# Splitting, hashing and GpSimd's order in a fused attention and MoE kernel: two buffers for the parts of q and k, four bit-sum matmuls per head

## The edit

- `qk_hi` and `qk_lo` have two buffers, used by turns of the heads, and a semaphore for each. The split of head `i + 2` waits for bit sums and placement of head `i`, no longer of head `i + 1`.
- The projection's two parts lie side by side in one weight tile `p_both` (rows 0 to 31 the upper, 64 to 95 the lower part), so that one matmul over `qk_hi` makes both products; a second, with `p_up`, adds the product with `qk_lo`. That is four matmuls per head. The lower sums land in other partitions of the bank: ScalarE copies them with a minus sign to `minus_lo` (new, `lower_sums`), and VectorE's `bit` compares the upper sums with that copy in place of 0.
- `bit` moves from `j == 3` to `j == 4`, the code sums from `j == 4, 5` to `j == 5` and `j == 0` of the next head, and the first `mark` from `j == 4` to the end of `j == 5`. The marks are placed in four DMAs per head, two per half.
- GpSimd: the early weight split and the split of x come ahead of the addition of the attention output, and the scaling of x is apart from its split. The early weights load one pair later, w_raw's second buffer and the gain at head 4 in place of head 0.

```diff
...
@@ -153,12 +154,14 @@
         with ExitStack() as att:
             qk_raw = sb(att, "qk_raw", [P, 2, SEQ], F32)
             v_raw = sb(att, "v_raw", [P, 2, QT, DH], F32)
-            qk_hi = sb(att, "qk_hi", [P, SEQ], F32R)
-            qk_lo = sb(att, "qk_lo", [P, SEQ], F32R)
+            qk_hi = sb(att, "qk_hi", [P, 2, SEQ], F32R)
+            qk_lo = sb(att, "qk_lo", [P, 2, SEQ], F32R)
             marks = sb(att, "marks", [P, SEQ], F32R)
             bits = sb(att, "bits", [P, HALF], F32R)
-            p_hi = sb(att, "p_hi", [P, 2, P], F32R)
-            p_lo = sb(att, "p_lo", [P, 2, P], F32R)
+
+            p_both = sb(att, "p_both", [P, 2, P], F32R)
+            p_up = sb(att, "p_up", [P, 2, P], F32R)
+            minus_lo = sb(att, "minus_lo", [BITROWS, HALF], F32)
             codes_raw = sb(att, "codes_raw", [P, 2, P], F32)
             codes_sb = sb(att, "codes_sb", [P, 2, P], F32R)
             q_hh = sb(att, "q_hh", [P, 2, SEQ], F32R)
...
@@ -448,23 +451,25 @@
                     if i > 0:
                         place_hi(i, s)
                     sp.wait_ge(s_lo, i + 1)
-                    sp.dma_start(q_lm[0:DH, s].bitcast(F32), qk_lo[0:DH].bitcast(F32)).then_inc(s_dl, 16)
-                    sp.dma_start(k_hl[DH:P, s].bitcast(F32), qk_lo[DH:P].bitcast(F32)).then_inc(s_dl, 16)
+                    sp.dma_start(q_lm[0:DH, s].bitcast(F32), qk_lo[0:DH, s].bitcast(F32)).then_inc(s_dl[s], 16)
+                    sp.dma_start(k_hl[DH:P, s].bitcast(F32), qk_lo[DH:P, s].bitcast(F32)).then_inc(s_dl[s], 16)
 
                 def place_hi(i, s):
                     sp.wait_ge(s_hi, i + 1)
                     for to in (q_hh[0:DH, s], q_hh[DH:P, s]):
-                        sp.dma_start(to.bitcast(F32), qk_hi[0:DH].bitcast(F32)).then_inc(s_dh, 16)
+                        sp.dma_start(to.bitcast(F32), qk_hi[0:DH, s].bitcast(F32)).then_inc(s_dh[s], 16)
                     for to in (k_hl[0:DH, s], k_hm[0:DH, s]):
-                        sp.dma_start(to.bitcast(F32), qk_hi[DH:P].bitcast(F32)).then_inc(s_dh, 16)
-
-                def place_marks(i, s):
+                        sp.dma_start(to.bitcast(F32), qk_hi[DH:P, s].bitcast(F32)).then_inc(s_dh[s], 16)
+
+                def place_marks(i, s, half):
                     if not exists(i, NHEAD):
                         return
-                    sp.wait_ge(s_mk, 2 * (i + 1))
+                    sp.wait_ge(s_mk, 2 * i + half + 1)
                     upto(s_sc, sp, QT * (i - 1))
-                    sp.dma_start(q_lm[DH:P, s].bitcast(F32), marks[0:DH].bitcast(F32)).then_inc(s_md, 16)
-                    sp.dma_start(k_hm[DH:P, s].bitcast(F32), marks[DH:P].bitcast(F32)).then_inc(s_md, 16)
+                    cols = slice(HALF * half, HALF * half + HALF)
+                    for to, rows in ((q_lm, slice(0, DH)), (k_hm, slice(DH, P))):
+                        sp.dma_start(to[DH:P, s, cols].bitcast(F32),
+                                     marks[rows, cols].bitcast(F32)).then_inc(s_md, 16)
 
                 def spread_inverse(i, h):
 
@@ -509,21 +514,22 @@
                         i = 2 * t + h
                         before = i - 1
                         pair = t if h else t - 1
-                        place_marks(i + 1, 1 - h)
                         if i == 0:
-                            sp.dma_start(w_raw[:, 0, :], w1[0]).then_inc(wld[0], 16)
+                            place_marks(i + 1, 1 - h, 0)
+                        place_marks(i + 1, 1 - h, 1)
+                        spread_inverse(before, 1 - h)
+                        if h == 1 and exists(t, NEARLY + 1):
+                            upto(s_el, sp, t)
+                            sp.dma_start(w_raw[:, 0, :], w1[t]).then_inc(wld[0], 16)
+                        if i == 4:
                             sp.dma_start(g_sb[:], g_ln).then_inc(c_g, 16)
                             sp.dma_start(w_raw[:, 1, :], w1[NEARLY + 1]).then_inc(wld[1], 16)
-                        spread_inverse(before, 1 - h)
                         load_v(i + 3, 1 - h)
                         move_pv(before, 1 - h)
                         spread_inverse_2(before, 1 - h, pair)
                         place(i + 2, h)
                         load_qk(i + 4, h)
-                    if exists(t, NEARLY):
-                        sp.wait_ge(s_el, t + 1)
-                        sp.dma_start(w_raw[:, 0, :], w1[t + 1] if isinstance(t, int) else w1[
-                            bass.ds(t + 1, 1)].rearrange("a p n -> (a p) n")).then_inc(wld[0], 16)
+                        place_marks(i + 2, h, 0)
                 for t in range(NPAIR):
                     body(t)
                 spread_inverse(NHEAD - 1, 1)
...
@@ -557,14 +563,17 @@
 
                     if not exists(i, NHEAD):
                         return
+                    if i % 2 == 0:
+                        upto(s_add, pool, i - 3)
 
                     pool.wait_ge(ldq[s], LOAD * (head + s))
-                    pool.wait_ge(s_bits, i)
-                    upto(s_dh, pool, PLACED_HI * (i - 1))
-                    pool.wait_ge(s_dl, PLACED_LO * i)
-                    nc.gpsimd.tensor_copy(qk_hi[:], qk_raw[:, s]).then_inc(s_hi, 1)
+                    if i >= 2:
+                        pool.wait_ge(s_bits, i - 1)
+                        upto(s_dh[s], pool, PLACED_HI * (head - 1 + s))
+                        pool.wait_ge(s_dl[s], PLACED_LO * head)
+                    nc.gpsimd.tensor_copy(qk_hi[:, s], qk_raw[:, s]).then_inc(s_hi, 1)
                     pool.wait_ge(s_hi, i + 1)
-                    nc.gpsimd.tensor_tensor(qk_lo[:], qk_raw[:, s], qk_hi[:], ALU.subtract).then_inc(s_lo, 1)
+                    nc.gpsimd.tensor_tensor(qk_lo[:, s], qk_raw[:, s], qk_hi[:, s], ALU.subtract).then_inc(s_lo, 1)
 
                 def add_pv(i, h):
 
@@ -574,11 +583,16 @@
                     pool.wait_ge(s_lo, min(i + 4, NHEAD))
                     upto(s_vl, pool, min(i + 3, NHEAD))
                     upto(s_add, pool, i)
+
+                    if i % 2:
+                        upto(s_el, pool, min((i + 1) // 2, NEARLY))
+                    else:
+                        upto(s_xl, pool, i // 2)
                     pool.wait_ge(s_sh[h], LOAD * (i // 2 + 1))
                     pool.wait_ge(s_pe, GROUPS * (i + 1))
                     nc.gpsimd.tensor_tensor(x_f32[mine], pv_sb[mine, h], moved[mine], ALU.add).then_inc(s_add, 1)
 
-                def finish_x(t):
+                def scale_x(t):
 
                     if not exists(t, NPAIR):
                         return
@@ -587,6 +601,11 @@
                     x = x_f32[:].rearrange("p (j n) -> p j n", j=QT)
                     nc.gpsimd.tensor_tensor(x, x, inv_all[:].rearrange("p (n j) -> p j n", j=QT),
                                             ALU.mult).then_inc(s_xm, 1)
+
+                def split_x(t):
+
+                    if not exists(t, NPAIR):
+                        return
                     pool.wait_ge(s_xm, t + 1)
                     nc.gpsimd.tensor_copy(x_of(x_hi, t), x_f32[:]).then_inc(s_xh, 1)
                     pool.wait_ge(s_xh, t + 1)
@@ -597,7 +616,6 @@
 
                     if not exists(f, NEARLY):
                         return
-                    pool.wait_ge(s_add, 2 * f + 1)
                     pool.wait_ge(wld[0], 16 * (f + 1))
                     nc.gpsimd.tensor_copy(early(we_hi, f), w_raw[:, 0, :]).then_inc(s_eh, 1)
                     pool.wait_ge(s_eh, f + 1)
...
@@ -618,11 +637,14 @@
                         i = 2 * t + h
                         split_qk(i + 2, h, t + 1)
                         split_v(i + 1, 1 - h, t + h)
+
+                        if h == 0:
+                            early_split(t - 1)
+                        else:
+                            split_x(t - 1)
                         add_pv(i - 1, 1 - h)
                         if h == 0:
-                            finish_x(t - 1)
-                        else:
-                            early_split(t)
+                            scale_x(t - 1)
                 for t in range(NPAIR):
                     body(t)
 
@@ -650,6 +672,15 @@
                                          ps[jj % 2][:, :, 0:HALF], ACT.Exp, bias=nmax[:, jj % 2:jj % 2 + 1],
                                          scale=SCALE, accum_out=rowsum[:, jj // QT, jj % QT, 0:1]).then_inc(s_exp, 1)
 
+                def lower_sums(i):
+
+                    if not exists(i, NHEAD):
+                        return
+                    act.wait_ge(s_bits, i + 1)
+                    upto(s_bit, act, i)
+                    nc.scalar.activation(minus_lo[:], pm[DH:DH + BITROWS, 0:HALF], ACT.Copy,
+                                         scale=-1.0).then_inc(s_neg, 1)
+
                 def probs_hi(t, jj, g):
                     b = bank_of(jj, g)
                     act.wait_ge(s_tr[b], fills(t, jj, g) + 1)
@@ -667,17 +698,19 @@
 
                 act.wait_ge(c_proj, 16)
```

(92 more changed lines are left out.)

## What the kernel has to compute

```python
def _attn_ref(q, k, v, proj):                      # q, k, v: (2, 8, 768, 64), proj: (64, 6)
    scale = 1.0 / np.sqrt(D)
    q_bits = (np.einsum('bhsd,dk->bhsk', q, proj) > 0).astype(np.int64)
    k_bits = (np.einsum('bhsd,dk->bhsk', k, proj) > 0).astype(np.int64)
    powers = 2 ** np.arange(n_bits)
    q_bucket = np.sum(q_bits * powers, axis=-1)
    k_bucket = np.sum(k_bits * powers, axis=-1)
    mask = q_bucket[:, :, :, None] == k_bucket[:, :, None, :]
    scores = scale * np.matmul(q, k.transpose(0, 1, 3, 2))
    scores = np.where(mask, scores, -1000000000.0)
    attn = np.exp(scores - np.max(scores, axis=-1, keepdims=True))
    attn = attn / (np.sum(attn, axis=-1, keepdims=True) + 1e-09)
    return np.matmul(attn, v).astype(np.float32)

def _moe_ref(x, w_in, w_out):                      # x: (1536, 512), d_ff 2048
    h = x @ w_in
    g = h * np.tanh(softplus(h))
    return g @ w_out

# _moe2_ref: h = x @ w_in (d_ff 1024); h * softmax(h); normalised over the row, times g_ln; @ w_out
```

## Baseline

| what | before |
|---|---|
| median of three runs | 652.1 us (651.54 to 654.01) |
| the profiled execution, its own time | 652.75 us |
| its span | 650.9 us |
| TensorE busy, share of the span | 632.0 us, 97% |
| VectorE busy | 456.4 us, 70% |
| ScalarE busy | 389.0 us, 60% |
| GpSimd busy | 191.6 us, 29% |

### One profiled run, no edit

One profiled execution on the slowest core, in us unless ns is written; L12 is line 12 of the kernel. 1 busy time (PEld: TensorE's weight loads), 2 busy tenths in 40 slices (PEclk: granted clock), 3 DMA queues, 4 the chain that ended last, 5 costly groups with the idle time before them and its releaser, 6 DMA issues. The chain is left out here.

```text
span 650.9 us, 10497 instructions
## 1 busy us (share of the span) xinstructions
PE 632.0 (97%) x3428; PEld 546.5 (84%) x3428; DVE 456.4 (70%) x855; ACT 389.0 (60%) x716; POOL 191.6 (29%) x171
## 2 busy tenths in 40 slices
PE   8979999999999999999999999999999999999997
PEld 5879899888999998888888888888888878888885
DVE  4869888888888896888556555576666666565753
ACT  5758777777777795766445444465555345454552
POOL 4246766676566851000000000000000023332330
PEclk9989999999999999999999999999999999999999
DMA  7768686876878731232000000011110013324231
GB/s 207 205 153 220 153 216 173 185 189 158 217 172 217 162 82 50 64 130 65 1 1 0 1 0 2 0 49 49 48 50 32 1 39 75 89 74 74 72 82 48
DMA packets 49555, 61.95 MB, mean 95 GB/s; under 512 B 29552, under 2 KB 32112, under 8 KB 49520
## 3 DMA queue, kind: packets, MB, share of 16 engines
q1 hardware_dynamic: 26000, 55.58, 32.3%
q10 hardware_dynamic: 23520, 5.93, 4.4%
HBM read 25.40 MB, written 3.19 MB: 44 GB/s over the span
## 5 line engine op out<-in xcount | busy, mean ns | idle before, releaser
L743 DVE TENSOR_SCALAR_CACHE_REDUCE junk<-scores 128x768 bf16<-128x768 f32 x96 | 91.5, 953 | 16.6 <-PE scores L857 15.5
L749 DVE TENSOR_TENSOR pt_lo<-probs_t,pt_hi 128x512 fp32r<-128x512 f32 x144 | 95.8, 685 | 7.5 <-ACT pt_hi L656 6.1
L656 ACT ACTIVATE pt_hi<-probs_t 128x512 fp32r<-128x512 f32 x144 | 80.9, 596 | 25.6 <-PE probs_t L871 24.5
L996 ACT ACTIVATE u_sb<-h 128x512 f32<-128x512 f32 x48 | 28.7, 598 | 112.4 <-PE h L359 112.4
L1149 POOL TENSOR_TENSOR st<-st 128x1 f32<-128x1 f32 x12 | 10.7, 894 | 288.2 <-DVE st L1249 288.2
L649 ACT ACTIVATE probs<-scores,nmax 128x768 f32<-128x768 f32 x96 | 86.5, 901 | 10.6 <-DVE junk L743 8.5
L871 PE MATMUL probs_t<-id_sb,probs 128*128 128x128 f32 x576 | 79.8, 274 | 1.4 <-DVE pt_lo L749 0.7
L895 PE MATMUL pv_out<-pt_hi,v_hl 128*128 128x256 f32 x288 | 79.7, 306 | 0.0
L871 PEld LDWEIGHTS probs_t<-id_sb,probs 128*128 128x128 f32 x576 | 67.9, 140 | 7.2 <-issue 1.5
L895 PE MATMUL pv_out<-pt_lo,v_hl 128*128 128x256 f32 x288 | 73.1, 283 | 0.0
L856 PE MATMUL scores<-k_hl,q_hh 128*128 128x384 f32 x192 | 65.3, 340 | 2.5 <-DMA k_hm<-marks 0.8
(11 more groups left out here) (134 smaller groups left out, 1526.4 us busy)
## 6 DMA issues: line engine op xcount, KB each, us to landing
w_raw<-in_w SPq DMA_DIRECT2D x16, 512.0 KB, 4.0
qk_raw<-in_qk_t SPq DMA_DIRECT2D x15, 384.0 KB, 5.1
q_hh<-qk_hi SPq DMA_DIRECT2D x30, 192.0 KB, 3.9
w_raw<-in_w SPq DMA_DIRECT2D x16, 256.0 KB, 2.6
v_raw<-in_v SPq DMA_DIRECT2D x16, 192.0 KB, 2.7
q_lm<-qk_lo SPq DMA_DIRECT2D x16, 192.0 KB, 4.5
k_hl<-qk_lo SPq DMA_DIRECT2D x16, 192.0 KB, 4.8
moved<-pv_sb SPq DMA_DIRECT2D x16, 192.0 KB, 3.0
```

What stands on the lines that cost most here:

```text
L656: nc.scalar.activation(blocks(pt_hi, jj, g), bankful(jj, g), ACT.Copy).then_inc(s_ph[b], 1)
L743: nc.vector.tensor_scalar(junk[:, j % 2], ps[j % 2][:, :, 0:HALF], -SCALE, None, ALU.mult, ALU.min, accum_out=nmax[:, j % 2:j % 2 + 1]).th ...
L749: nc.vector.tensor_tensor(blocks(pt_lo, jj, g), bankful(jj, g), blocks(pt_hi, jj, g), ALU.subtract).then_inc(s_pl[b], 1)
```

## Expected

TensorE was taken to set the attention's pace. The prediction wrote 652.1 - 5.5 (matmuls) - 9 (waits) + 3 (copy) = 638.6 us, said 639.5 us, and gave a range of 634 to 646 us.

## On the chip

New time over old: 0.970, so faster.

| what | before | after |
|---|---|---|
| median | 652.15 us (651.54 to 654.01, 4 runs) | 632.84 us (632.66 to 633.07, 4 runs) |
| ratio, 95% interval | | 0.970 (0.9685 to 0.9715) |
| span of the profiled execution | 650.9 us | 631.0 us |
| TensorE busy | 632.0 us, 97% | 622.6 us, 99% |
| ScalarE busy | 389.0 us | 397.5 us |

All of the gain lies in the attention: the first feed-forward matmul starts at 229.6 us where it started at 249.0 us, 19.4 us sooner.

What follows compares the result with a forecast made beforehand.

Steps and rivals of the forecast that it cites:

- the price of a matmul: TensorE's hash in the attention: two fewer matmuls per head save 0.34 us, 5.5 us over 16 heads.
- the waits to go: TensorE's waits for GpSimd's split and placed marks: 7 to 9 us go from 50 to 250 us, 1 us more outside.
- The steady waits: TensorE from 50 to 250 us: of 10 us waiting on single-buffer splits and queued marks, 7 to 9 us go.
- ScalarE's copy: Copy of minus the lower sums, about 0.47 us: costs 0.5 us at the start, later 0.15 us per head, 2.5 us.
- the code sums, one step later: Code sums moved one step later in the attention should wait little; no size given.
- The strongest way to the other side: Later code sums and bits make TensorE wait for marks and placement, 1.3 us per head: gain eaten, 656 us.

## Review

### Why the prediction was too cautious

**What was right: the direction, the bound, and the price of a matmul.** The prediction took TensorE's own sequence as what sets the attention's time, and two hash matmuls fewer per head as 0.34 us, 5.5 us in all. With six matmuls in place of four the changed kernel took 637.2 us, not 632.8; by the ratios to the kernel before, the four matmuls are worth 5.5 us (some 2 us either way), and the interval between heads differs by 0.33 us. The profile shows a 384-column matmul 0.34 us long, but the starts are 0.17 to 0.18 us apart, and the starts are what counts. The Trainium skill, on its page "TensorE: Matmul & The Clock Gate", in the section "Back-to-back issue gap", calls this spacing what matters for sustained throughput. For a single isolated matmul it gives a gap of columns over 2.4 plus 2.5 ns, an estimate of 162 ns for 384 columns, and for a stream of weight loads and matmuls a shorter one, 131 ns for 512 columns. The trace, a stream, is near the first and not as low as the second.

**The main cause of the measured gain: TensorE no longer waits for GpSimd's split and for placement.** Of the 19.3 us, 5.5 us are matmuls; the other 14 us are waits that went, and what came with them. The time between heads fell from 14.96 to 13.75 us, of which six against four matmuls explain 0.33 us and waits the other 0.88 us (9.7 us over 11 intervals); the start's stall is the rest, 4.7 us. Not all of the 14 us stood in the profile as idle time: TensorE's idle time fell from 18.9 to 8.4 us. The rest was busy time, in part from the lower clock behind the stall. Built up one by one from the kernel before, the later loads took the time to 644.8 us (6.6 us less), GpSimd's new order to 640.8 us (4.0 us less, by times), and with two buffers and the later hash steps, still six matmuls, it was 637.2 us (about 2.5 us less by the ratios; their intervals overlap, but the mean time between heads fell too, from 14.27 to 14.08 us). These shares belong to this sequence. They don't add in any other: four matmuls with the waits of one buffer took 640.7 us, just what six did with one buffer, so the matmuls seem worth 0 or 5.5 us by whether a buffer's chain is longer than TensorE's work.

**The step that failed first: the waits to go, sized at 9 us, of which 1 us outside the stretch from 50 to 250 us.** They were 14 us. Most of the error is the start. The prediction put down 1 us for all that lies outside that stretch, though TensorE's waits before 50 us hold one of 3.6 us ahead of the fourth head's bit sums, shown as "issue". GpSimd's split for them had waited 15.3 us for placement, and behind the stall TensorE ran for a while at the lower of its two clock levels (granted clock 0.50 from 40 to 42 us, 1.2 GHz, after TensorE had been idle for 3.6 us). In the kernel before (TensorE's wait; GpSimd's split; busy time from 40 to 42 us):

```profile
PE hash L820 <- issue: 3.6, 1, 3.6
```

```profile
37.06 0.82 POOL L565 CAST qk_hi<-qk_raw 128x768 fp32r<-128x768 f32 x1 [15.28 <-DMA k_hl<-qk_lo]
```

```profile
40.00:42.00 2.00, 2.00 (x8) 2.00 (x9) 0.00 (x0) 0.00 (x0) 1.23 (x2) 0.50 0.03 8
```

The two intervals from the third head's bit sums to the fifth's took 33.9 us before and 28.5 us after: 5.4 us, of which 0.7 us are matmuls. With the loads alone moved they took 28.7 us, so the loads did it. With the first loads put back into the changed kernel, which has two buffers, it took 637.2 us, and TensorE stood still 3.9 us for the marks instead. The 1 MB of weights stood ahead of placement and marks in transfers that already filled the DMA engines (share of 1.05 from 34 to 36 us): 192 KB of placement took 10.5 us to land with them and 4.4 us without them ahead. The Trainium skill's page "DMA: Bandwidth & Descriptors", in the section "Issuing engines are not separate DMA queues", has DMAs that the scalar, sync or gpsimd engine starts run on the same 16 DMA engines; by that, another issuer would hardly have helped here, which no run here tried.

**The steady waits were named, but with half of the reason, and a little low.** The prediction put down 8 us between 50 and 250 us; they were 9.7 us. It blamed the single buffer: a split "must first see the one buffer placed". In the kernel before that wait held up the stalled fourth head, and two later ones a little (at most 0.9 us of the 5.6 us that TensorE waited for splits from 50 us on). From the ninth head on it stood only ahead of every second head's split, and there it cost little (14.2 to 14.5 us between heads, against 14.08 us for six matmuls without any wait). The long intervals of 15.2 us came from GpSimd's order: the addition of the attention output waited 4 us for its DMA, the whole finish of x (5.1 us) followed, and only then the split that TensorE needed next. Two kernels show it. With the order alone added to the later loads, on one buffer, the intervals fell from 14.64 to 14.27 us on average. With the old order put into the changed kernel, two buffers and all, it took 638.9 us, 6 us more, with six waits for the split, in every second head. But the single buffer is no smaller a cause once the order is mended: its waits put back into the changed kernel cost 7.9 us (640.7 us). With the new order on one buffer, GpSimd's wait for placement grew from 4.1 to 34.8 us, and the chain over the buffer held the head at 14.3 to 14.4 us. That chain is GpSimd's split of q, k and v (4.3 us in one head), the DMA queue's way to the last placement (4.9 us) and its landing (5.4 us). So the full saving needs both cures, and each conceals the other in the trace of before.

**The cost that was not there: ScalarE's copy.** The prediction allowed 3 us: 0.5 at the start, 0.15 us per head later. The size of the copy was right (0.48 us). But in the steady stretch TensorE is busy 40.0 of 40 us with the copy and without it, and the matmul saving arrives whole. At 88% busy, ScalarE still had room, and the code sums, one step later, wait for nobody. At the start the first transposes of the probabilities came at 13.6 us, 0.4 us later than before; that is not shown to be the copy's doing, as they also came at 13.6 us in the kernel before with the loads alone moved, which has no copy. The strongest way to the other side, 1.3 us per head of waits for marks, did not show at all between 50 and 250 us.

**A slip besides.** The terms as written (652.1 - 5.5 - 9 + 3) give 640.6 us, not 638.6; the prediction of 639.5 us was lower than its own sum. It made the error smaller than it should have been. Against 640.6 us, 5 us more of waits that went and 3 us of copy that did not come make up about the 7.8 us to the measured time. And the 656 us of the other side fit waits of 1.3 us in some 13 heads on top of 639.5 us, not in all 16.

**What stays open.** The later loads also took 0.3 us off the mean steady interval; whether through the marks, which in the kernel before stood in the DMA queue behind a wait for the weight split, or through less traffic, was not separated. TensorE's 2.2 us of waits ahead of the scores from 50 to 250 us were gone with them, which speaks for the marks in part. The marks in four DMAs and the later steps of the hash were only run together with the two buffers, so the 2.5 us are theirs in common.

### What to carry to other kernels

Look at the interval from one turn of a pipeline to the next, at the same instruction, not at the sum of waits: 15.2 and 14.2 us by turns told at once that something done every second head set the pace. Here that was GpSimd's finish of x ahead of a split. If two chains feed the same consumer (an engine's order and a buffer's turnaround), shortening one only uncovers the other, and saved instructions on the bottleneck engine pay only when both are shorter than its work. Read the start by itself: a bulk load that nobody needs soon can cost several us when placements wait behind it.

### What the runs showed of the hardware

- An idle stretch cost more than its length. The changed kernel with the first loads put back to the first head has TensorE idle from about 37.4 to 41.3 us, then runs at a granted clock of 0.50 in the stretch from 42 to 44 us: the wait is 3.9 us, the interval between heads 5.7 us longer.
- DMA landing times depend on what is queued: the halved marks (96 KB) landed in a median of 2.2 us in the kernel after (issued from 20 to 38 us) and took over 9 us, for the last two of `k_hm`, with 1 MB of weights issued 7 to 10 us ahead of them.
- A 128x768 split subtraction took 1.83 us on GpSimd, beside 0.95 us for the same shape on VectorE (the last `x_lo`, one instruction).
